# Second MLP of a fused attention and two-MLP kernel: Strassen products moved from the down to the up projection, larger tiles, streamed weights

**Profile.** How to read it: one execution, slowest core, us unless ns; L and a number is a source line. 1 busy time by engine, 2 the same in 40 slices (tenths; PEclk the granted TensorE clock), 3 DMA queues, 4 the chain that set the end, 5 groups by cost and what they waited for, 6 DMA issues and landing times.

```text
span 1008.8 us, 22903 instructions
## 1 busy us (share of the span) xinstructions
PE 988.1 (98%) x9792; PEld 975.2 (97%) x9792; DVE 505.8 (50%) x1011; ACT 378.4 (38%) x645; POOL 131.0 (13%) x128
## 2 busy tenths in 40 slices
PE   5999999999999999999989999999999999999997
PEld 4999999999999999999989999999999999999997
DVE  4663434354343424322546556565665656556564
ACT  3342222222221222251434444454454544544453
POOL 1123306152320000062100000000000000000000
PEclk9999999999999999999999999999999999999999
DMA  9453555273635320065880102101020210102000
GB/s 365 169 209 121 194 182 207 96 260 110 226 126 188 106 84 2 32 199 155 344 273 22 43 22 62 42 21 42 21 62 3 60 42 21 42 21 62 0 22 22
DMA packets 41793, 107.93 MB, mean 107 GB/s; under 512 B 2817, under 2 KB 29441, under 8 KB 39681
## 3 DMA queue, kind: packets, MB, share of 16 engines
q1 hardware_dynamic: 27904, 79.70, 22.0%
q0 software_dynamic: 13824, 27.27, 9.0%
HBM read 73.40 MB, written 33.55 MB: 106 GB/s over the span
## 4 chain that ended last, share of the span: by engine, by line
PE 94%; DMA 4%; DVE 1%; issue 1%; ACT 0%; POOL 0%; DVEq 0%; POOLq 0%
PE mlp L449 20%; PE mlp L451 20%; PE mlp L450 20%; PE scores_ps L451 4%; PE scores_ps L450 4%; PE scores_ps L449 4%; PE attn_ps L449 4%; PE attn_ps L451 4%; PE attn_ps L450 4%; PE attn_ps L442 3%; DMA wc<-wc_scratch 2%; PE scores_ps L418 2%; DMA y_scratch<-y_stage 1%; PE trans_ps L451 1%; PE trans_ps L450 1%; PE trans_ps L449 1%
## 5 line engine op out<-in xcount | busy, mean ns | idle before, releaser
L449 PE MATMUL mlp<-x_hi,w_hi 128*128 128x384 f32 x576 | 197.2, 342 | 1.6 <-issue 1.6
L451 PE MATMUL mlp<-x_lo,w_hi 128*128 128x384 f32 x576 | 193.3, 336 | 0.0
L450 PE MATMUL mlp<-x_hi,w_lo 128*128 128x384 f32 x576 | 193.1, 335 | 0.0
L449 PE MATMUL mlp<-y,w_in_hi 128*128 128x256 f32 x576 | 163.7, 284 | 3.1 <-DMA wc<-wc_scratch 3.1
L451 PE MATMUL mlp<-y,w_in_hi 128*128 128x256 f32 x576 | 163.7, 284 | 0.0
L450 PE MATMUL mlp<-y,w_in_lo 128*128 128x256 f32 x576 | 163.7, 284 | 0.0
L449 PEld LDWEIGHTS mlp<-y,w_in_hi 128*128 128x128 f32 x576 | 111.1, 193 | 3.3 <-issue 3.3
L856 DVE SCALAR_TENSOR_TENSOR g_f<-g_f,mlp 128x512 f32<-128x512 f32 x72 | 49.4, 686 | 127.4 <-ACT g_f L699 127.4
L449 PEld LDWEIGHTS mlp<-x_hi,w_hi 128*128 128x128 f32 x576 | 108.6, 188 | 3.6 <-issue 1.7
L451 PEld LDWEIGHTS mlp<-y,w_in_hi 128*128 128x128 f32 x576 | 111.3, 193 | 0.0
L450 PEld LDWEIGHTS mlp<-y,w_in_lo 128*128 128x128 f32 x576 | 111.2, 193 | 0.0
(11 more groups left out here) (97 smaller groups left out, 2047.7 us busy)
## 6 DMA issues: line engine op xcount, KB each, us to landing
qk_raw<-qk_l SPq DMA_DIRECT2D x24, 768.0 KB, 8.0
wc_scratch<-stage_a SPq DMA_DIRECT2D x8, 1792.0 KB, 8.6
wc<-wc_scratch POOLq DMA_DIRECT2D x8, 1792.0 KB, 11.5
v_raw<-v_l SPq DMA_DIRECT2D x24, 512.0 KB, 4.4
y_scratch<-y_stage SPq DMA_DIRECT2D x32, 384.0 KB, 2.5
y<-y_scratch POOLq DMA_DIRECT2D x24, 512.0 KB, 4.9
stage_a<-w SPq DMA_DIRECT2D x6, 768.0 KB, 6.9
stage_b<-w_out SPq DMA_DIRECT2D x8, 512.0 KB, 7.0
```

What stands on the lines that cost most here:

```text
L449: pe.matmul(out_ap, a_hi, b_hi, start=first, stop=False, skip_group_check=beside)
L450: pe.matmul(out_ap, a_lo, b_hi, start=False, stop=False, skip_group_check=beside)
L451: return pe.matmul(out_ap, a_hi, b_lo, start=False, stop=last, skip_group_check=beside)
```

**Timings so far.**

| | before |
|---|---|
| time, median of 3 runs (lowest to highest) | 1012.54 us (1012.16 to 1013.75) |
| the profiled execution, its time and its span | 1010.6 us, 1008.8 us |
| PE busy | 988.1 us (98%) |
| DVE, ACT, POOL busy | 505.8 us (50%), 378.4 us (38%), 131.0 us (13%) |
| idle of PE before the second MLP, ended by the load of combined weights | 3.1 us |
| queue of GpSimd (q0) | 27.27 MB, busy 9.0% of 16 engines' span |
| load of one piece of combined weights, 1792 KB, issue to landing, median | 11.5 us |
| ScalarE copy 128x640 from SBUF, VectorE subtraction 128x640 | 739 ns, 824 ns |
| granted TensorE clock, mean | 0.997 |

**Computes.**

```python
def _moe_ref(x, w1, w2, w3, w_out):                 # x: 3072 x 512, d_ff 768
    h = np.maximum(np.maximum(x @ w1, x @ w2), x @ w3)
    return (h @ w_out).astype(np.float32)

def _moe2_ref(x, w_in, w_out):                      # d_model 512, d_ff 2048
    h = x @ w_in
    neg, pos = h <= -1.0, h >= 1.0
    g = np.where(pos, h, np.where(neg, 0.0, (h + 1.0) ** 2 / 4.0))
    return (g @ w_out).astype(np.float32)

def reference(**kwargs):
    attn_out = _attn_ref(**attn_kwargs)             # chunked attention, 4 x 8 heads x 768 x 64
    x = attn_out.transpose(0, 2, 1, 3).reshape(B * S, H * D)
    x = _moe_ref(x=x, **moe_kwargs)
    return _moe2_ref(x=x, **moe2_kwargs)
```

**Modification.** The Strassen scheme goes from the down to the up projection. Tiles of the second MLP grow from 256 to 768 tokens (four tiles of eight pairs, 32 periods). In a period, seven up products (each 2 x 3 matmuls of 384 columns) alternate between two PSUM banks; ScalarE copies the first three out and VectorE folds the other four into the four quarters in `up`. The down projection is plain, 512 columns wide, into six banks that stay for a whole tile; its six parts (six matmuls each) are placed between the products, one and a half periods behind. The split and combined weights of both projections are prepared by GpSimd during the first MLP, stored to DRAM, and loaded again for each period (1792 KB and 1024 KB), two buffers each. The first MLP's result is stored once in float32 and its combinations are made per tile. The second layer of the last tile of the first MLP is placed between the first products. The second MLP's loops are written out in full on TensorE, ScalarE and VectorE.

```diff
+TU = 2 * TT
+TILES_B = TOKENS // TU
+SUBS = TU // P
+PERIODS = TILES_B * PAIRS
+W_RAW, W_SUMS, W_COLS = 4 * 2 * P, 5 * 2 * P, 7 * 2 * P
+WO_COLS = 2 * DM
+Y_SUMS, Y_COLS = 5 * TT, 7 * TT
+ITEMS = 2 * PAIRS
+PRODUCTS = (("m1", 0, P, 4), ("m2", 3 * P, 2 * P, 5), ("m5", 2 * P, 2 * P, 6), ("m3", 10 * P, P, 1),
+            ("m4", 12 * P, P, 0), ("m7", 8 * P, P, 3), ("m6", 6 * P, P, 2))
+Y_PARTS = (slice(0, 2 * TT), slice(2 * TT, 4 * TT), slice(4 * TT, 5 * TT), slice(5 * TT, 7 * TT))
+HI_ORDER = (0, 3, 1, 2)
...
-        pair_ps = {1: attn_ps[:, BANK:2 * BANK], 5: scores_ps[:, 0:BANK], 3: scores_ps[:, BANK:2 * BANK], 7: trans_ps[:, :]}
-        prod = {m + i: b[:, i * HALF_D:(i + 1) * HALF_D] for m, b in pair_ps.items() for i in range(2)}
+        prod = (mlp[0][:, 0:TT], mlp[1][:, 0:TT])
+        out_acc = (mlp[2], attn_ps[:, 0:BANK], attn_ps[:, BANK:2 * BANK], scores_ps[:, 0:BANK],
+                   scores_ps[:, BANK:2 * BANK], trans_ps[:, :])
...
+            def load_wi(g):
+                pool.dma_start(wi[g % 2].rearrange("p h c -> p (h c)"), wi_scratch[g % PAIRS]).then_inc(wi_in[g % 2], 16)
+            def load_wo(g):
+                pool.dma_start(wo[:, g % 2].rearrange("p h f d -> p (h f d)"), wo_scratch[g % PAIRS]).then_inc(wo_in[g % 2], 16)
+            pool.wait_ge(w_stored, 16 * ITEMS)
+            pool.wait_ge(mlp_done, TG * (TILES - 2) + L1G)
+            pool.wait_ge(x_lo_done, GROUPS)
+            load_wi(0)
             pool.wait_ge(mlp_done, TG * (TILES - 1) + L1G)
...
+            load_wi(1)
+            load_wo(0)
+            load_wo(1)
+            for g in range(PERIODS - 2):
+                if g >= 2:
+                    pool.wait_ge(down_done, SUBS * (g - 1))
+                    load_wo(g)
+                pool.wait_ge(prod_done, 7 * (g + 1))
+                load_wi(g + 2)
+            for g in range(PERIODS - 2, PERIODS):
+                pool.wait_ge(down_done, SUBS * (g - 1))
+                load_wo(g)
...
-                bank = mlp[L2_BANK[d]]
+                bank = out_acc[1 + d] if t == TILES - 1 else mlp[L2_BANK[d]]
...
-                for d in range(KD):
-                    layer2(t, a, d)
+                if t < TILES - 1:
+                    for d in range(KD):
+                        layer2(t, a, d)
...
+            def product(g, i):
+                u, p = divmod(g, PAIRS)
+                if g == 0 and i < 2:
+                    h_wait(pe, (h_part_done, h_max2_done)[i], TILES - 1, KF1 - 1)
+                elif i < 2:
+                    pe.wait_ge(folded, 6 * (g - 1) + 5 + i)
+                elif i < 5:
+                    pe.wait_ge(copied, 3 * g + i - 1)
                 else:
...
+                    pe.wait_ge(folded, 6 * g + i - 2)
+                if i == 0:
+                    pe.wait_ge(wi_in[g % 2], 16 * (g // 2 + 1))
+                    if p == 0:
+                        pe.wait_ge(yc_split, 8 * (u + 1))
+                _, wcol, step, y = PRODUCTS[i]
+                for j in range(2):
+                    wcols = slice(wcol + step * j, wcol + step * j + P)
+                    ycols = slice(y * TT, (y + 1) * TT)
+                    last = three(prod[(g + i) % 2], (wi[g % 2][:, 0, wcols], wi[g % 2][:, 1, wcols],
+                                                     yc[u % 2][:, j, 0, ycols], yc[u % 2][:, j, 1, ycols]), j == 0, j == 1)
+                last.then_inc(prod_done, 1)
+            def down_half(g, s, f):
+                tok = slice(s * P, (s + 1) * P)
+                return three(out_acc[s], (g_hl[:, g % 2, 0, f, tok], g_hl[:, g % 2, 1, f, tok],
+                                          wo[:, g % 2, 0, f], wo[:, g % 2, 1, f]),
+                             g % PAIRS == 0 and f == 0, g % PAIRS == PAIRS - 1 and f == 1)
+            def down(g, s):
+                u, p = divmod(g, PAIRS)
+                if s == 0:
+                    pe.wait_ge(wo_in[g % 2], 16 * (g // 2 + 1))
+                    pe.wait_ge(g_split, 2 * (g + 1))
                 if p == 0:
...
+                    if u:
+                        pe.wait_ge(out_copied, SUBS * (u - 1) + s + 1)
+                    elif s == 0:
+                        pe.wait_ge(y_copied, KD * (TILES + 1))
+                down_half(g, s, 0)
+                down_half(g, s, 1).then_inc(down_done, 1)
+            product(0, 0)
+            product(0, 1)
+            for d in range(KD):
+                layer2(TILES - 1, 1, d)
+                product(0, 2 + d)
+            product(0, 6)
+            for g in range(1, PERIODS):
+                for i in range(7):
+                    product(g, i)
+                    if i < SUBS:
+                        gd, s = down_of(g, i)
+                        if gd >= 0:
+                            down(gd, s)
+            for s in range(SUBS // 2, SUBS):
+                down(PERIODS - 2, s)
+            g = PERIODS - 1
+            pe.wait_ge(wo_in[g % 2], 16 * (g // 2 + 1))
+            pe.wait_ge(g_split, 2 * g + 1)
+            for s in range(SUBS):
+                down_half(g, s, 0)
+            pe.wait_ge(g_split, 2 * g + 2)
+            for s in range(SUBS):
+                down_half(g, s, 1).then_inc(down_done, 1)
...
+            def copy_product(g, i):
+                act.wait_ge(prod_done, 7 * g + i + 1)
+                if g >= 2:
+                    act.wait_ge(g_done, 2 * (g - 1))
+                copy(up[:, g % 2, *((0, 0), (1, 0), (0, 1))[i]], prod[(g + i) % 2]).then_inc(copied, 1)
+            def bent(g, f):
+                act.wait_ge(folded, 6 * g + 5 + f)
+                if g:
+                    act.wait_ge(g_split, 2 * (g - 1) + f + 1)
+                act.activation(ramp[:, f], up[:, g % 2, f].rearrange("p t c -> p (t c)"), ACT.Relu, bias=half_col[:, 0:1],
+                               scale=0.5).then_inc(ramp_done, 1)
+                act.wait_ge(ramp_done, 2 * g + f + 1)
+                act.activation(ramp[:, f], ramp[:, f], ACT.Square).then_inc(square_done, 1)
+            def g_high(g, f):
+                act.wait_ge(g_done, 2 * g + f + 1)
+                if g >= 2:
+                    act.wait_ge(down_done, SUBS * (g - 1))
+                copy(g_hl[:, g % 2, 0, f], ramp[:, f]).then_inc(g_hi_done, 1)
+            def copy_out(u, s):
+                act.wait_ge(down_done, SUBS * (PAIRS * u + PAIRS - 1) + s + 1)
+                if u:
+                    act.wait_ge(out_stored[s], 16 * u)
+                copy(out_stage[:, s], out_acc[s]).then_inc(out_copied, 1)
+            for g in range(PERIODS):
+                u, p = divmod(g, PAIRS)
+                if g:
+                    bent(g - 1, 1)
+                copy_product(g, 0)
+                if g:
+                    g_high(g - 1, 0)
+                copy_product(g, 1)
+                if g:
+                    g_high(g - 1, 1)
                 else:
...
+                    y_out(TILES - 1, 0)
+                copy_product(g, 2)
+                if g == 0:
+                    for d in range(1, KD):
+                        y_out(TILES - 1, d)
+                if u and p == 0:
+                    for s in range(2):
+                        copy_out(u - 1, s)
+                if u and p == 1:
+                    for s in range(2, SUBS):
+                        copy_out(u - 1, s)
+                if u + 1 < TILES_B and p in (2, 5):
+                    yc_high(u + 1, p // 5)
+                bent(g, 0)
+            g = PERIODS - 1
+            bent(g, 1)
+            g_high(g, 0)
+            g_high(g, 1)
+            for s in range(SUBS):
+                copy_out(TILES_B - 1, s)
...
+            def first_difference(g):
+                dve.wait_ge(copied, 3 * g + 2)
+                c = up[:, g % 2]
+                dve.tensor_tensor(c[:, 1, 1], c[:, 0, 0], c[:, 1, 0], ALU.subtract).then_inc(folded, 1)
+            def less_m5(g):
+                dve.wait_ge(copied, 3 * g + 3)
+                dve.wait_ge(folded, 6 * g + 1)
+                c = up[:, g % 2]
+                dve.tensor_tensor(c[:, 0, 0], c[:, 0, 0], c[:, 0, 1], ALU.subtract).then_inc(folded, 1)
+            def fold(g, i):
+                dve.wait_ge(prod_done, 7 * g + i + 1)
+                dve.wait_ge(folded, 6 * g + i - 1)
+                c, m = up[:, g % 2], prod[(g + i) % 2]
+                if i == 3:
+                    dve.tensor_tensor(c[:, :, 1], c[:, :, 1], wide(m), ALU.subtract).then_inc(folded, 1)
+                elif i == 4:
+                    dve.tensor_tensor(c[:, :, 0], c[:, :, 0], wide(m), ALU.add).then_inc(folded, 1)
+                elif i == 5:
+                    dve.tensor_tensor(c[:, 0, 0], c[:, 0, 0], m, ALU.add).then_inc(folded, 1)
+                else:
+                    dve.tensor_tensor(c[:, 1, 1], c[:, 1, 1], m, ALU.add).then_inc(folded, 1)
+            def g_values(g, f):
+                dve.wait_ge(square_done, 2 * g + f + 1)
```

(208 more changed lines are left out.)

316 lines of the change are left out of this document (97 added, 219 removed).

**Estimate beforehand.** The prediction took TensorE, never idle, to bound the second MLP, so only the cost per matmul could move there. Sum: 1012.5 - 23 - 3 - 3 + 1 = 984.5 us, range 979 to 998.

**After the run.**

| | before | after |
|---|---|---|
| time, median of 4 executions (lowest to highest) | 1012.35 us (1011.75 to 1013.75) | 989.43 us (988.71 to 989.84) |
| the profiled execution, its time and its span | 1010.6 us, 1008.8 us | 989.49 us, 987.7 us |
| matmuls on TensorE | 9792 | 7968 |
| PE, PEld busy | 98%, 97% | 98%, 92% |

What follows compares the result with a forecast made beforehand.

Steps and rivals of the forecast that it cites:

- second MLP: 4320 x 120.0 ns to 1344 x 173.3 + 1152 x 226.7 ns: TensorE in the second MLP: same columns in fewer, wider matmuls, 517 us before and 494 us after, minus 23 us.
- entry: Start of the second MLP: TensorE's 3.1 us wait for the load of combined weights goes, minus 3 us.
- wait before the last down products: End of the second MLP: a new wait of some 1 us for the last activation, plus 1 us.
- last matmul to the end: Kernel end: six joining operations after the last matmul become one copy and a store, about minus 3 us.
- The mis-sized term: Second MLP: 512-column matmuls estimated at 0.227 us each, by the line through the 256- and 384-column steps.
- The strongest objection: Second MLP weight stream: loads one after the other make periods 18.1 us, kernel about 1070 us; held unlikely, slower overall 0.09.
- The vector and scalar work: Second MLP: grows to 8 to 10 us of a 15.4 us period, 2.4 us at the tightest bank reuse; hides.

Runs made afterwards that it cites:

- run 228: Not a follow-up run or kernel: an uninterrupted run of 512-column matmuls, whose steps are 228, 232, 231, 227, 226, 227 ns, then 226 or 227.

**Why the prediction was right, and which term of it was mis-sized.**

The forecast was 984.5 us (979 to 998), faster; the kernel takes 989.43 us, down from 1012.35, and the direction and the range hold. **The main cause is the number of matmuls.** The second MLP streams the same 1,105,920 columns before and after, in 4320 matmuls before and 2496 after. Each matmul, with its weight load, costs about 13.3 ns beyond its columns: undisturbed steps are 120.0 ns for 256 columns, 173.3 for 384 and 226.7 for 512, against 106.7, 160 and 213.3 ns at one column per cycle of 2.4 GHz, which is what 128 more columns cost (53.3 ns). 1824 x 13.3 ns = 24.3 us. Shown by the opposite edit: with each 512-column matmul split into two of 256, and nothing else changed, the kernel took 997.8 us, 8.4 us more. The steps account for it: 1152 x 13.3 ns = 15.3 us more, less 5.4 us that the 512-column matmuls had lost between those of 384, less 2.5 us since 256-column steps took 118.9 ns there, plus 0.9 us elsewhere. How much of the 13.3 ns is the matmul and how much its weight load, no run shows.

The Trainium skill (TensorE: Matmul & The Clock Gate, "Wait — 56ns, not 53.3ns?") gives a fixed cost of about 2.5 ns for each of back-to-back matmuls at the full clock, by which the 1824 matmuls would be worth an estimated 4.6 us. That figure is too small for this kernel: with a weight load before every matmul its traces show 13.3 ns at all three lengths.

Where the 21.1 us between the two profiled executions went, from the step of each matmul in the two traces:

| term | predicted | measured |
|---|---|---|
| second MLP: 4320 x 120.0 ns to 1344 x 173.3 + 1152 x 226.7 ns | -23 | -24.3 |
| the two lengths in turn | 0 | +6.2 |
| entry: wait and slow matmuls before (4.9 us), waits after (2.6 us) | -3 | -2.3 |
| wait before the last down products | +1 | +0.6 |
| last matmul to the end | -3 | -2.3 |
| start and first seven tiles of the first MLP | 0 | +1.2 |
| sum (spans: -21.1) | -28 | -20.9 |

**The mis-sized term** is the step of the 512-column matmul, put on the line through the 256- and 384-column steps at 0.227 us. That line is right where 512-column matmuls follow each other: 0.2267 us. In the new stage six of them alternate with six of 384 columns, and there they take 231.4 ns on average, the 384-column ones 0.6 ns more than alone: 5.4 + 0.8 us over the stage, or 15.64 us a period and not 15.44.

Three experiments narrow this down. With the weight stream taken out after two periods the time was 989.18 us and the steps the same, so it is not the memory traffic. In a kernel with runs of twelve in place of six, an already met wait before each down part changed nothing (989.03 us against 989.32 without), so it is not the waits. With products and down parts of one length the excess was gone: steps of 173.35 ns in 923.26 us with 384 columns for all, 226.8 ns in 1053.69 us with 512 for all. Runs of twelve in place of six did not help (989.32 us): the second six of a 512-column run had nearly settled, 1.37 us after 1.39, but the product behind them took 1.07 us and not 1.04. 256 columns in turn with 384 had no such cost (118.9 and 174.1 ns).

The kernel with 512 columns for all shows what the steps are: behind a wait of 0.4 us near its end, six steps take 1.39 us, six more 1.37, and then 1.36. So the change from 384 to 512 columns unsettles the stream as that wait does, it needs about nine matmuls of 512 columns to come back to 226.7 ns, and in the steady part of the new stage it has six. What in TensorE does this was not found; it may sit in how far weight loads run ahead, which was only argued.

A smaller slip of the sum went the other way. The 0.1196 us a matmul were 100 us by 836, but 836 counts those that reach over the edges of the stretch; the starts are 0.1200 us apart. With that, and with 0.1733 us for 0.173, the fewer matmuls give 24.3 us and not 23.

**Entry.** The wait for the combined weights went, as forecast. It had cost more than its 3.1 us: from 1.2 us after the restart on the matmuls ran at half the clock, 15 of them with steps of 213 ns and not 120 and two with a part of that, 1.5 us in all. Busy time by stretch in the kernel before (start:end, length, busy us of PE, PEld, DVE, ACT and POOL with counts, granted clock, DMA share, GB/s):

```profile
521.00:523.00 2.00, 1.81 (x13) 1.81 (x14) 0.00 (x0) 0.00 (x0) 0.00 (x0) 0.85 0.61 109
523.00:525.00 2.00, 2.00 (x11) 2.00 (x11) 0.00 (x0) 0.00 (x0) 0.00 (x0) 0.50 0.03 8
525.00:527.00 2.00, 2.00 (x16) 2.00 (x16) 0.00 (x0) 1.20 (x2) 0.00 (x0) 0.80 0.00 0
```

The granted clock of 0.50 is 1.2 GHz of 2.4; steps of 213 ns for 256 columns agree. The prediction overlooked this, and on the other side a new wait: in the second period no down parts stand between the products yet, and TensorE waits 1.5 us for ScalarE to copy out the first product, since ScalarE is busy with the activations of the period before (until 491.31 us), and then 0.7 us before the first down part; with the slow first steps behind each it is 2.6 us. The two things overlooked, 1.8 us and 2.6 us, nearly cancel, so that the term came out at -2.3 is luck as much as reading.

**The strongest objection**, a weight stream too slow for its period (about 1070 us), did not come true: pieces of 1792 KB landed in 7.5 us, not 11.5, and TensorE never waited for one. The 11.5 us were the median of eight loads, seven of them issued in groups of two and three: they took from 7.3 us to 24.9 us. The vector and scalar work hid, as predicted: TensorE waits for nothing between 495 and 975 us.

**The start and the first MLP** took 1.2 us more in the profiled execution after. In six later executions with the same code up to there, the time from the first matmul to the last tile of the first MLP ranged from 424.6 to 426.0 us (before 424.4, after 425.5), so this is put down to scatter; with one trace of the kernel before that is not shown.

**What to carry to other kernels.**

Where TensorE never idles, count matmuls and not only columns: every weight load and matmul pair costs a fixed time beyond its columns (13.3 ns here, 11% of a 256-column step, 6% of a 512-column one), so a scheme that saves the same share of columns is better applied where it leaves the wide matmuls wide. Read the step from the starts of successive matmuls of the same stretch, and check it in the mixture that the new kernel will run: a step measured in a long stream of one length need not hold in runs of six. A count of instructions in a stretch takes in those at its edges; the distance of starts does not. A wait of TensorE can cost more than its length, when the clock is cut behind it.

**What the runs showed of the hardware that was not expected.**

- Matmuls of 384 and 512 columns in runs of six: the steps of a 512-column run behind a 384-column one were 229, 233, 236, 224, 231, 236 ns in every period, and further down an uninterrupted run 228, 232, 231, 227, 226, 227 ns and then 226 or 227 throughout. A 512-column run of twelve made the next six 384-column steps 171, 175, 178, 185, 176, 182 ns. Alternating six and six cost 33 ns a pair (2433 ns, where 2400 would be undisturbed), twelve and twelve twice that; one length alone cost nothing in the steady stage.
- The same two series of steps can follow an idle TensorE, with one length on both sides of it: with 512 columns for all 229, 233, 236, 224, 231, 236, 228, 233, 230 and then 227 ns from the second matmul behind an idle time of 0.4 us on, with 384 for all 171, 175, 178, 185, 175, 182 and then 173 ns from the third behind one of 1.3 us. Behind 0.7 us at the entry of the kernel after only the first three steps were long.
- After an idle time of 3.1 us at the entry of the second MLP, the granted clock of the kernel before fell to 0.50, 1.2 us behind the restart; after the idle times of 1.5 and 0.7 us at the entry of the second MLP in the kernel after, it stayed at 1.00.
- 206 GB/s of loads into SBUF beside a TensorE that is never idle changed none of its steps: 501 matmuls in 100 us with them and without.
